# The lower part of one middle tile, made by GpSimd instead of VectorE, in a fused attention and two-layer kernel

**Profiler page.** How to read it: one execution, slowest core, us unless ns; L and a number is a source line. 1 busy time by engine, 2 the same in 40 slices (tenths; PEclk the granted TensorE clock), 3 DMA queues, 4 the chain that set the end, 5 groups by cost and what they waited for, 6 DMA issues and landing times.

```text
span 2152.0 us, 27748 instructions
## 1 busy us (share of the span) xinstructions
PE 2142.4 (100%) x9613; PEld 1802.7 (84%) x9613; DVE 1419.1 (66%) x2147; ACT 1302.1 (61%) x2205; POOL 321.8 (15%) x471
## 2 busy tenths in 40 slices
PE   9999999999999999999999999999999999999999
PEld 7788888888988888888898888888898888888888
DVE  6676656666866666666557777777786666666654
ACT  6676656665765555554557666666676555455554
POOL 0532121121660000000053000000067000000000
PEclk9999999999999999999999999999999999999999
DMA  8101211111111010110111101101111001010000
GB/s 318 44 20 55 69 49 60 59 57 64 45 62 40 1 40 1 40 37 1 64 40 52 40 1 40 40 0 37 59 45 62 34 7 40 1 40 30 7 20 18
DMA packets 58124, 93.54 MB, mean 43 GB/s; under 512 B 4480, under 2 KB 32640, under 8 KB 57984
## 3 DMA queue, kind: packets, MB, share of 16 engines
q1 hardware_dynamic: 57984, 91.77, 12.4%
HBM read 67.11 MB, written 24.64 MB: 43 GB/s over the span
## 4 chain that ended last, share of the span: by engine, by line
PE 97%; DVE 1%; ACT 1%; POOL 1%; DMA 0%; issue 0%; SPq 0%; ACTq 0%; DVEq 0%
PE ring L367 51%; PE acc L367 41%; PE acc L551 2%; PE ring L551 2%; PE ring L612 1%; DMA qk_raw<-k 0%; POOL w L511 0%; ACT w_raw L827 0%; SPq L378 0%; ACT w L841 0%; DVE xp L1241 0%; DVE gp L1302 0%; POOL w_raw L500 0%; POOL w_raw L499 0%; PE ring L578 0%
## 5 line engine op out<-in xcount | busy, mean ns | idle before, releaser
L367 PE MATMUL ring<-xp,w 128*128 128x512 f32 (+1 forms) x5040 | 1269.9, 387 | 0.4 <-DVE work L1256 0.3
L367 PEld LDWEIGHTS ring<-xp,w 128*128 128x128 f32 x5040 | 945.6, 188 | 178.9 <-DVE ring L1248 1.3
L367 PE MATMUL acc<-gp,wo 128*128 128x512 f32 (+1 forms) x4032 | 1032.3, 385 | 1.7 <-DVE gp L1302 1.0
L367 PEld LDWEIGHTS acc<-gp,wo 128*128 128x128 f32 x4032 | 755.8, 188 | 146.5 <-DVE gp L1302 3.1
L1256 DVE TENSOR_TENSOR work<-ring,work 128x512 f32<-128x512 f32 (+1 forms) x240 | 163.3, 680 | 243.5 <-PE ring L367 241.8
L974 ACT ACTIVATE gp<-work 128x512 fp32r<-128x512 f32 (+1 forms) x144 | 90.0, 625 | 316.4 <-DVE work L1282 316.4
L1248 DVE TENSOR_TENSOR ring<-ring,work 128x512 f32<-128x512 f32 (+1 forms) x240 | 165.0, 687 | 158.8 <-PE ring L367 158.0
L1302 DVE TENSOR_TENSOR gp<-work,gp 128x512 fp32r<-128x512 f32 (+1 forms) x240 | 169.0, 704 | 101.4 <-ACT gp L974 92.2
L1307 DVE TENSOR_TENSOR gp<-work,gp 128x512 fp32r<-128x512 f32 (+1 forms) x240 | 165.1, 688 | 103.0 <-ACT gp L982 103.0
L905 ACT ACTIVATE work<-ring 128x512 f32<-128x512 f32 (+1 forms) x240 | 141.4, 589 | 106.4 <-PE ring L367 106.3
L899 ACT ACTIVATE ring<-ring 128x512 f32<-128x512 f32 (+1 forms) x240 | 137.7, 574 | 16.7 <-PE ring L367 0.8
(11 more groups left out here) (106 smaller groups left out, 1585.6 us busy)
## 6 DMA issues: line engine op xcount, KB each, us to landing
raw<-v_t SPq DMA_DIRECT2D x20, 512.0 KB, 5.2
x_kept<-out_sb SPq DMA_DIRECT2D x20, 512.0 KB, 2.9
raw<-x_kept SPq DMA_DIRECT2D x20, 512.0 KB, 4.9
out_t<-out_sb SPq DMA_DIRECT2D x20, 512.0 KB, 3.0
wo_raw<-w_out SPq DMA_DIRECT2D x28, 256.0 KB, 2.9
qk_raw<-q SPq DMA_DIRECT2D x25, 256.0 KB, 2.7
qk_raw<-k SPq DMA_DIRECT2D x25, 256.0 KB, 2.9
qk_raw<-q SPq DMA_DIRECT2D x14, 384.0 KB, 7.0
```

The source lines that it names most:

```text
L367: ins = nc.tensor.matmul(out, w[c][a], x[c][d], start=first and n == 0, stop=last and n == len(terms) - 1, skip_group_check=True)
```

**Timings so far.**

| | before |
|---|---|
| median of 3 runs | 2153.63 us (2153.42 to 2153.76) |
| the profiled execution, its time | 2153.76 us |
| its span in the trace | 2152.0 us |
| TensorE busy | 2142.4 us |
| VectorE busy | 1419.1 us |
| ScalarE busy | 1302.1 us |
| GpSimd busy | 321.8 us |
| granted TensorE clock, whole span | 1.0 |

**Reference program.**

```python
# attention: B, N, C = 2, 6016, 256
qn = q / (np.linalg.norm(q, axis=1, keepdims=True) + 1e-06)
kn = k / (np.linalg.norm(k, axis=1, keepdims=True) + 1e-06)
a = softmax(kn.transpose(0, 2, 1) @ qn / tau)
x = (v @ a).reshape(12032, 256)
# first layer, d_ff = 2048
h = x @ w_in
x = (h - np.tanh(h)) @ w_out
# second layer, d_ff = 1536
out = (sigmoid(x @ w_gate) * (x @ w_val)) @ w2_out
```

**Change tried.** The subtraction `lo21`, which writes the lower part of tile 21, moves from VectorE's order of work to GpSimd's. On GpSimd it stands in every quad of phase "A", after the quad's units of weights, ahead of `group_acc`. Operands, shapes, semaphores and consumers are those of before.

```diff
+            def lo21(Q):
+                pool.wait_ge(hi21_done, Q.hidden + 1)
+                pool.tensor_tensor(gp[:, 3, LO, 0:Q.cols], work[:, W21, 0:Q.cols], gp[:, 3, HI, 0:Q.cols].bitcast(F32),
+                                   ALU.subtract).then_inc(lo21_done, 1)
+
             for Q in quads:
                 for n in units_at(Q):
                     combine7(*n)
                     lo7(*n)
                 for n in wo_units_at(Q):
                     wo_lo(*n)
+                if Q.ph == "A":
+                    lo21(Q)
                 g = group_at(quads[Q.s - 1]) if Q.s > 0 else None
                 if g is not None:
                     group_acc(g)
...
-            def lo21(Q):
-                dve.wait_ge(hi21_done, Q.hidden + 1)
-                V.tensor_tensor(gp[:, 3, LO, 0:Q.cols], work[:, W21, 0:Q.cols], gp[:, 3, HI, 0:Q.cols].bitcast(F32), ALU.subtract)\
-                 .then_inc(lo21_done, 1)
-
...
                 tile21(Q)
                 lo22(Q, 2)
-                lo21(Q)
                 n = Q.g + 1
```

**Estimate beforehand.** The prediction took TensorE to bound the kernel and added waits for tile 21 of 42 us (sixth pairs), 17 us (first pairs) and 2 us (other quads), 61 us in all, for 2215 us, range 2196 to 2233.

**Effect.** Run time went up by 4.5%.

The changed kernel takes 2250.6 us (2249.44 to 2251.94) against 2153.64 us: 97 us more, a ratio of 1.045 with a 95% interval of [1.0438, 1.0463]. The span of the profiled execution went from 2152.0 to 2248.2 us, by 96.2 us.

What follows compares the result with a forecast made beforehand.

Steps and rivals of the forecast that it cites:

- TensorE sets the time, and VectorE's relief gives back almost nothing: Whole span: TensorE's longest wait for VectorE is 1.0 us, so taking 96 operations of 0.69 us off VectorE gains almost nothing.
- In quads without weights nothing waits: Quads without weights: GpSimd is free, and VectorE's tile 21 was ready 7 us before its matmuls, so nothing should wait.
- The price of the operation itself: The subtraction on GpSimd: 1.2 to 1.5 us, estimated from 3.01 us for four operations half as wide.
- In quads with weights the tile is late, again and again: Quads with weights: the subtraction stands behind the remainders, tile 21 is about 3.5 us late, recurring after each stall; 61 us.
- the twelve quads of the two sixth pairs: Twelve quads with both kinds of weights, in the sixth pairs: 3.5 us late each, 42 us.
- seven quads of first pairs: Seven quads with both kinds of weights: wider blocks, and attention matmuls in four, cover more; about 2.4 us each, 17 us.
- the three quads with one kind of weights: One quad with combined weights alone and two with output weights alone: 2 us together.
- The time before plus 61 us of waits is the time after: Whole kernel: the waits for tile 21 sum to 61 us, giving a predicted time of 2215 us.
- The strongest way to the other side: Other waits absorb the delay or freed VectorE shortens hidden gaps, ending near 2150 us; within 0.2% 5%, faster 2%.

**Why the prediction was wrong.**

The forecast was 2215 us, with a range of 2196 to 2233; the kernel took 2250.6. It is slower by 97 us because the subtraction for tile 21 stands in GpSimd's order behind the remainders of the weights, so that TensorE waits for it 61.8 us in all, and because TensorE, having waited, then runs for a time at half its clock: it is 35.0 us longer busy, and about 33 of these are the clock (half of the 65.1 us in which it was busy at 1.2 GHz, an estimate). With the same operation on the same engine, ahead of those remainders, the kernel took 2153.41 us against 2153.65 before the change: nothing of the loss is left.

- **TensorE sets the time, and VectorE's relief gives back almost nothing: right.** VectorE's busy time fell from 1419.1 to 1378.2 us. With the subtraction ahead of the weights the relief is the same, and the time is that of before, a ratio of 0.9999 [0.9989, 1.0008].
- **In quads without weights nothing waits: right.** In one such quad the tile was ready at 470.1 us and read at 476.2, and none of the 20 waits for it lies in such a quad. The price of the operation itself, estimated at 1.2 to 1.5 us, was 1.50 us on average against 0.69 on VectorE, and 1.53 in that quad; the estimate was scaled from four operations taken as half as wide, of which one is a quarter as wide. The Trainium skill, "GPSIMD Engine Reference", section 3.1, has two-operand elementwise work about twice as slow there as on VectorE; the trace agrees, with 2.2.
- **In quads with weights the tile is late, again and again: right, and the total in part by luck.** The forecast put the twelve quads of the two sixth pairs at 3.5 us each, 42 us; the waits there are 3.6 to 4.1 us, 45.2 in all. It put seven quads of first pairs at about 2.4 us each, 17 us, because wider blocks and, in four of them, attention matmuls would cover more. The four are 0.95 us each and the other three 3.64 us, 14.7 us in all: wider blocks alone covered next to nothing. For the three quads with one kind of weights it put 2 us; one of them waits 1.83 us, the others not at all. In sum 61.8 us were measured and 61 forecast, since a term that was 3 us too small and one that was 2 us too large nearly cancel.
- **The time before plus 61 us of waits is the time after: this step failed.** It counted only the time in which TensorE stands still and took every matmul for as fast as before, without a reason given. The sum had no term for the granted clock, which fell from 1.0 to 0.983 over the span and to 0.50 (1.2 GHz) behind a wait of 4.06 us, where six matmuls took 2.61 us instead of 1.38. TensorE's busy time grew by 35.0 us with the same number of matmuls. Nor did the range, which ended at 2233 us, leave room for it.
- **That the waits cause the fall is shown, not only argued.** With 16 unused matmuls put into each of the 12 waits of the sixth pairs, and GpSimd's order left as in the change, the clock there was 1.00, the six matmuls took 1.48 us, and the kernel took 2228.3 us, 22.3 less than the changed one. With the waits halved to 29.6 us by moving the subtraction ahead of one of the two kinds of weights, the loss at TensorE beyond the waits fell to 16.3 us, and the kernel took 2198.1 us. The Trainium skill, "TensorE: Matmul & The Clock Gate", section "HAM oscillation — how this bites in real kernels", tells of the same pattern with waits for transfers: each stretch of work starts at the lower clock again. For waits on another engine the trace agrees in the main: 14 of the 15 waits of 3.55 us and more were followed by matmuls at the lower level, the 15th was not.
- **The strongest way to the other side, that other waits absorb the delay or that the freed VectorE shortens hidden gaps: it did not happen.** TensorE's other waits were 6.0 us in all before, 3.8 of them for transfers, and 5.6 after, so there was little to absorb; and with VectorE freed and no wait for the tile the time moved by 0.2 us, as above.

The 35 us are not split to the last microsecond. Of the estimated 33 us of the clock, 25.5 lie in the sixth pairs, where filling the waits gave 22.3 us back, and 7 in the first pairs, where the clock also fell (three matmuls at 1.48 us instead of 0.84 behind a wait of 3.64 us). The remaining 2 us may be the slower start of matmuls behind a wait (at full clock six matmuls took 1.49 us behind one and 1.38 otherwise); this was not tested by itself.

**What to carry to other kernels.**

When an operation moves to an idle engine, its price can be set less by its duration than by what stands ahead of it in that engine's order. Here, put where its input is ready and ahead of work that waits for something later, it cost nothing, with a median of 1602 ns instead of 692. When TensorE is the limit and comes to wait, count the wait and then the slower matmuls behind it: here 62 us of waiting cost 97. Relief for an engine for which TensorE hardly waits was worth nothing: 42 us less work on VectorE moved the time by 0.2 us.

**What the runs showed of the hardware that was not expected.**

A wait does not always bring the clock down. Waits of 3.60 and 3.68 us followed each other in one sixth pair, and only the second was followed by slow matmuls:

```profile
568.28 1.49 PE L367 MATMUL acc<-gp,wo 128*128 128x448 f32 x6 [3.60 <-POOL gp L538]
...
581.35 2.61 PE L367 MATMUL acc<-gp,wo 128*128 128x448 f32 x6 [3.68 <-POOL gp L538]
```

In the changed kernel 14 of 15 waits of 3.55 us and more were followed by the lower level, and none of the five of 1.83 us and less. In the kernel with the waits halved it was 8 of 16, and length does not tell them apart: one of 1.83 us was followed by slow matmuls, one of 1.94 us too, one of 1.92 us was not. How far the waits before it, or anything else, decide which of two equal waits does it was not tried.
